# Retention in a fused kernel: scores and outputs in 64 by 64 tiles, decays moved from the queries to the outputs

**Profiler page.** How to read it: one execution, slowest core, us unless ns; L and a number is a source line. 1 busy time by engine, 2 the same in 40 slices (tenths; PEclk the granted TensorE clock), 3 DMA queues, 4 the chain that set the end, 5 groups by cost and what they waited for, 6 DMA issues and landing times.

```text
span 658.6 us, 10704 instructions
## 1 busy us (share of the span) xinstructions
PE 650.1 (99%) x4092; PEld 570.9 (87%) x4092; DVE 406.0 (62%) x682; ACT 266.8 (41%) x502; POOL 302.7 (46%) x229
## 2 busy tenths in 40 slices
PE   7999999999999999999999999999999999999998
PEld 5888888888888888999999999999999999999896
DVE  4769786075175177037666766666666666666666
ACT  1344567256166156134333433343333333333331
POOL 3549057547477226416644544356445422222232
PEclk7999999999999999999999999999999999999999
DMA  8996402762883707043454444754444458544412
GB/s 331 409 405 259 130 0 120 286 250 79 316 311 126 302 1 288 0 172 127 201 204 175 177 176 177 260 187 176 176 180 189 202 184 311 206 201 201 182 64 97
DMA packets 31010, 129.04 MB, mean 196 GB/s; under 512 B 2800, under 2 KB 12272, under 8 KB 22768
## 3 DMA queue, kind: packets, MB, share of 16 engines
q1 hardware_dynamic: 30528, 128.01, 50.5%
q10 hardware_dynamic: 432, 0.36, 0.2%
HBM read 100.57 MB, written 27.79 MB: 195 GB/s over the span
## 4 chain that ended last, share of the span: by engine, by line
PE 89%; POOL 4%; DMA 3%; DVE 1%; ACT 1%; issue 1%; SPq 0%; ACTq 0%; POOLq 0%
PE psum L1181 30%; PE psum L1157 26%; PE psum L1064 13%; PE psum L1095 12%; PE psum L1038 2%; PE psum L1002 2%; PE psum L1077 2%; DMA o_by_pair<-outs 1%; POOL win L486 1%; DMA qk<-qk 1%; PE psum L1032 1%; POOL pieces L516 1%; POOL qk L482 1%; PE psum L1016 1%; DMA outs_raw<-w_out 1%
## 5 line engine op out<-in xcount | busy, mean ns | idle before, releaser
L557 POOL TENSOR_TENSOR gs<-gate,gs 128x384 fp32r<-128x384 f32 x96 | 117.4, 1223 | 221.6 <-ACT gs L732 221.6
L1181 PE MATMUL psum<-o_ring,gs 128*128 128x512 f32 (+1 forms) x870 | 200.6, 389 | 0.0
L1181 PEld LDWEIGHTS psum<-o_ring,gs 128*128 128x128 f32 x870 | 162.3, 188 | 32.7
L1157 PE MATMUL psum<-toks,w_ring 128*128 128x384 f32 x1008 | 179.4, 335 | 0.1
L1157 PEld LDWEIGHTS psum<-toks,w_ring 128*128 128x128 f32 x1008 | 175.9, 188 | 2.2 <-ACT kept L710 0.5
L1064 PE MATMUL psum<-win,xs 128*128 128x512 f32 x432 | 103.2, 394 | 0.3 <-DVE xs L808 0.3
L1064 PEld LDWEIGHTS psum<-win,xs 128*128 128x128 f32 x432 | 79.8, 188 | 16.6 <-DVE xs L808 0.5
L917 DVE TENSOR_TENSOR psum<-psum,kept 128x384 f32<-128x384 f32 x47 | 26.6, 566 | 103.1 <-PE psum L1157 103.1
L732 ACT ACTIVATE gs<-gate 128x384 fp32r<-128x384 f32 x96 | 50.4, 525 | 97.3 <-DVE gate L929 97.3
L1095 PE MATMUL psum<-lnT,wout 128*128 128x512 f32 x384 | 88.3, 390 | 0.0
L1095 PEld LDWEIGHTS psum<-lnT,wout 128*128 128x128 f32 x384 | 71.9, 188 | 14.9
(11 more groups left out here) (81 smaller groups left out, 626.8 us busy)
## 6 DMA issues: line engine op xcount, KB each, us to landing
w_ring<-w_by_pair SPq DMA_DIRECT2D x24, 1792.0 KB, 8.8
o_ring<-o_by_pair SPq DMA_DIRECT2D x24, 1024.0 KB, 4.8
w_by_pair<-pieces SPq DMA_DIRECT2D x8, 1792.0 KB, 7.6
kv<-kv SPq DMA_DIRECT2D x16, 512.0 KB, 9.2
o_by_pair<-outs SPq DMA_DIRECT2D x8, 1024.0 KB, 9.9
qk<-qk SPq DMA_DIRECT2D x15, 512.0 KB, 8.3
out<-acc SPq DMA_DIRECT2D x17, 256.0 KB, 6.8
outs_raw<-w_out SPq DMA_DIRECT2D x8, 512.0 KB, 5.6
```

The lines of the kernel that those rows point to most:

```text
L557: pool.tensor_tensor(gs[i % 2][q][:, 1, :], gate[:, n % 2], gs[i % 2][q][:, 0, :].bitcast(F32), ALU.subtract).then_inc(gate_lo, 1)
L1157: last = pe.matmul(bank, w_ring[j][:, w, a, k, :], toks[g % 2][:, t, b, k, :], start=(first and k == 0 and (w, t) == (0, 0)), stop=(last_o ...
L1181: last = pe.matmul(ps_o[(m + part) % 4][:, to], gs[j][q][:, x, cols], o_ring[j][:, w, c, to], start=(c == 0 and (x, w) == (0, 0)), stop=(c ...
```

**Starting point.**

- time, median of 3 runs: 658.53 us (658.35 to 658.99)
- profiled execution: 660.52 us, its span 658.6 us
- busy: TensorE matmuls / weight loads: 650.1 us (99%) / 570.9 us (87%)
- busy: VectorE / ScalarE / GpSimd: 406.0 / 266.8 / 302.7 us
- retention, first scores of tile (0, 1) to the first matmul of the next layer: 11.01 to 69.67 us
- granted clock, 0 to 11 / 11 to 15 / 15 to 30 us: 0.94 / 0.50 / 0.95
- VectorE busy in 42.7 to 57.6 us / GpSimd: 13.74 / 13.26 us of 14.90

**Computes.**

```python
scores = scale * np.matmul(q, k.transpose(0, 1, 3, 2))
gamma = 1.0 - 2.0 ** (-5.0 - np.arange(H, dtype=np.float32))
pos = np.arange(S)
rel = pos[:, None] - pos[None, :]
Dmat = np.where(rel >= 0, gamma[:, None, None] ** rel[None, :, :], 0.0)
ret = scores * Dmat[None, :, :, :]
attn_out = np.matmul(ret, v).astype(np.float32)
x = attn_out.transpose(0, 2, 1, 3).reshape(B * S, H * D)
x = _moe_ref(x=x, **moe_kwargs)
return _moe2_ref(x=x, **moe2_kwargs)
```

**Patch.** Scores are made per half of the keys (64 by 64 tiles of TensorE); the second half of the keys is only multiplied with the second half of the queries. The masked scores times the values are contracted in two halves of 64 rows, each row half into a bank of its own; ScalarE copies one bank (`keep_half`), VectorE adds the other to it and multiplies by the decay of the queries (`keep_x`). So the queries enter the scores as loaded. The decay of the values moves from VectorE to GpSimd, but for the first tile. The decay table is loaded behind tile (0, 1), the table of masks grows, one warm-up matmul goes, and 1536 columns of PSUM are cleared at the start. On the host the halves of keys and values are exchanged for odd pairs.

```diff
--- before.py
+++ after.py
@@ -60,8 +60,10 @@
 BANK = 512
 
 TILE_SLOTS = 8
-WARM = 3
-TABLES = P + NT * PAIRS + NT * HEADS
+WARM = 2
+HALF = P // 2
+MASKS = 2 * P + 3 * HALF
+TABLES = MASKS + NT * PAIRS + NT * HEADS
 
 
 def decay_tables():
@@ -72,11 +74,17 @@
     q = np.repeat(q.reshape(PAIRS, 2, 1, SEQ), HDIM, axis=2).reshape(PAIRS, P, SEQ)
     steps = gamma[:, None] ** (P * np.arange(NT))[None, :]
     steps = np.repeat(steps.reshape(PAIRS, 2, 1, NT), HDIM, axis=2).reshape(PAIRS, P, NT)
+    exchanged = np.arange(P).reshape(2, HALF)[::-1].ravel()
+    q[1::2], steps[1::2] = q[1::2][:, exchanged], steps[1::2][:, exchanged]
     v = np.ones((NT * P, HEADS))
     v[:SEQ] = gamma[None, :] ** -pos[:, None].astype(np.float64)
     v[SEQ:SEQ + TAIL] = v[FULL * P:SEQ]
+    v = v.reshape(NT, P, PAIRS, 2)
+    v[:, :, 1::2] = v[:, exchanged, 1::2]
     v = v.reshape(NT, P, HEADS).transpose(1, 0, 2)
-    mask = np.triu(np.ones((P, P)))
+    whole, half = np.triu(np.ones((P, P))), np.triu(np.ones((HALF, HALF)))
+    upper, lower = np.concatenate([half, 0 * half]), np.concatenate([0 * half, half])
+    mask = np.concatenate([whole, whole[exchanged], upper, lower, upper], axis=1)
     f = lambda a: np.ascontiguousarray(a, dtype=np.float32)
     q = q[:, :, :P].transpose(1, 0, 2).reshape(P, PAIRS * P)
     tables = np.concatenate([mask, steps.transpose(1, 2, 0).reshape(P, NT * PAIRS), v.reshape(P, NT * HEADS)], axis=1)
@@ -171,9 +179,10 @@
         v_tails_s = [at(f"v_tail{j}", c + j * DM, [DM]) for j in range(2)]; c += 2 * DM
         qdec = at("qdec", c, [PAIRS * SEQ]); c += PAIRS * SEQ
         tables = at("tables", c, [TABLES]); c += -(-TABLES // 8) * 8
-        mask = tables[:, 0:P]
-        qsteps = tables[:, P:P + NT * PAIRS].rearrange("p (t c) -> p t c", t=NT)
-        vdec = tables[:, P + NT * PAIRS:TABLES].rearrange("p (t c) -> p t c", t=NT)
+        mask, mask_tail = tables[:, 0:2 * P].rearrange("p (b q) -> p b q", b=2), tables[:, 2 * P:MASKS].rearrange(
+            "p (b q) -> p b q", b=3)
+        qsteps = tables[:, MASKS:MASKS + NT * PAIRS].rearrange("p (t c) -> p t c", t=NT)
+        vdec = tables[:, MASKS + NT * PAIRS:TABLES].rearrange("p (t c) -> p t c", t=NT)
         ret = at("ret", c, [2, 2, PAIRS, P]); c += 2 * 2 * PAIRS * P
         ret_tail = at("ret_tail", c, [2, 2, PAIRS, TAIL]); c += 2 * 2 * PAIRS * TAIL
         STATES = 3
...
@@ -274,18 +283,18 @@
 
             return b * NT + t
 
-        def q_made(b, t):
-
-            return step(b, t) + 2
-
         def v_made(b, t):
 
             return step(b, t) + 1 - (b + t // FULL) // 2
 
-        def rows_at(b, t):
-
-            r0 = b % 2 * TAIL if t == FULL else 0
-            return slice(r0, r0 + SEQ_TILES[t][1])
+        def key_parts(b, t):
+
+            return ((0, 0, b % 2),) if t == FULL else ((0, 0, 0), (HALF, HALF, 1))
+
+        def half_of(at, p):
+
+            r = (at + p) % 2
+            return slice(r * HALF, (r + 1) * HALF)
 
         def place(b, t):
 
@@ -377,6 +386,8 @@
                 for t in range(FULL):
                     if (b, t) != (0, 0):
                         load_tile(b, t)
+                    if (b, t) == (0, 1):
+                        sp.dma_start(qdec[:, 0:PAIRS * P], q_decay).then_inc(qdec_in, 16)
                 load_qk(b, FULL)
                 if b == 0:
                     load_tail_values(0)
...
@@ -463,23 +474,21 @@
 
         @block.gpsimd
         def _(pool):
-            def decayed(b, t):
-                t0, nq = SEQ_TILES[t]
-                q = qk_of(b, t)[:, 0].rearrange("p c q -> p (c q)")
+            def decayed_values(b, t):
+
                 if (b, t) == (0, 0):
-                    half = 2 * nq
-                    pool.wait_ge(first_dec, 16)
-                    pool.wait_ge(first_in, 16)
-                    pool.tensor_tensor(q[:, 0:half], q[:, 0:half], qdec[:, 0:half], ALU.mult).then_inc(q_ready, 1)
-                    pool.wait_ge(qdec_in, 16)
-                    pool.wait_ge(qk_in[0], 16)
-                    pool.tensor_tensor(q[:, half:2 * half], q[:, half:2 * half], qdec[:, half:2 * half],
-                                       ALU.mult).then_inc(q_ready, 1)
+                    pool.wait_ge(tables_in, 16)
+                    pool.wait_ge(v_ready, 1)
                     return
-                if b == 0:
-                    pool.wait_ge(qdec_made, t)
-                pool.wait_ge(*qk_landed(b, t))
-                pool.tensor_tensor(q, q, qdec[:, PAIRS * t0:PAIRS * (t0 + nq)], ALU.mult).then_inc(q_ready, 1)
+                if t < FULL:
+                    pool.wait_ge(*kv_landed(b, t))
+                elif b % 2 == 0:
+                    pool.wait_ge(tail_in[b // 2], 16)
+                else:
+                    return
+                v = values(b, t, slice(0, DM)).rearrange("p (h c) -> p h c", h=HEADS)
+                dec = vdec[:, t, :].unsqueeze(2).to_broadcast([P, HEADS, HDIM])
+                pool.tensor_tensor(v, v, dec, ALU.mult).then_inc(v_ready, 1)
 
             def lo_win(k):
                 pool.wait_ge(win_hi, k + 1)
@@ -488,7 +497,7 @@
 
             for b in range(BATCH):
                 for t in range(NT):
-                    decayed(b, t)
+                    decayed_values(b, t)
                     if (b, t) in WIN_LO_AT:
                         lo_win(WIN_LO_AT.index((b, t)))
 
@@ -564,9 +573,6 @@
 
         @block.scalar
         def _(act):
-            half = 2 * P
-            act.dma_start(qdec[:, 0:half], q_decay[:, 0:half]).then_inc(first_dec, 16)
-            act.dma_start(qdec[:, half:2 * half], q_decay[:, half:2 * half]).then_inc(qdec_in, 16)
             act.dma_start(tables[:], const_tables).then_inc(tables_in, 16)
 
 
@@ -578,13 +584,12 @@
                     act.wait_ge(out_done, step(*divmod(u - STATES, UPDATES)) + 2)
                 act.activation(state[:, u % STATES, :], ps_update, ACT.Copy).then_inc(state_ready, 1)
 
-            def keep_x(b, t):
+            def keep_half(b, t):
                 t0, nq = SEQ_TILES[t]
                 i = step(b, t)
                 act.wait_ge(out_done, i + 1)
-                act.activation(acts[:, :, b * SEQ + t0:b * SEQ + t0 + nq].rearrange("p (c b) q -> p c b q", c=2),
-                               ps_out0[i % 2][:, :, 0:2 * nq].rearrange("p b (c q) -> p c b q", c=2),
-                               ACT.Copy).then_inc(x_ready, 1)
+                act.activation(acts[:, :, b * SEQ + t0:b * SEQ + t0 + nq], ps_out0[i % 2][:, 0, 0:PAIRS * nq].rearrange(
+                    "p (c q) -> p c q", c=PAIRS), ACT.Copy).then_inc(half_kept, 1)
 
             def hi_win(k):
                 act.wait_ge(win_in[k], 16)
@@ -593,20 +598,24 @@
             def hi_wout(k):
                 if k == 0:
                     act.wait_ge(consts_in, 16 * 2)
+                if k % 4 == 0:
+
+                    act.wait_ge(out_done, step(BATCH - 1, k // 4 + 2) + 1)
                 act.wait_ge(wout_in[k // 2], 16)
                 act.activation(wout[:, 0, k, :], wout_raw[:, k, :], ACT.Copy, scale=gln[:, k:k + 1]).then_inc(wout_hi, 1)
 
-            act.wait_ge(zeroed, 5)
+            act.wait_ge(zeroed, 4)
             act.activation(st(0, VAR), minus_half[:], ACT.Copy)
             for b in range(BATCH):
                 for t in range(NT):
                     if (b, t) != (0, 0):
-                        keep_x(*divmod(step(b, t) - 1, NT))
+                        keep_half(*divmod(step(b, t) - 1, NT))
                     if t < UPDATES:
                         keep_state(b, t)
                     if (b, t) in WIN_HI_AT:
                         hi_win(WIN_HI_AT.index((b, t)))
-            keep_x(BATCH - 1, NT - 1)
+
+            keep_half(BATCH - 1, NT - 1)
 
             def hi_pair(p, which):
                 hi, raw = w_block(p, 0)[which]
@@ -761,8 +770,7 @@
         def _(dve):
             dve.memset(zeros[:], 0.0).then_inc(zeroed, 1)
             dve.memset(ps_update, 0.0).then_inc(zeroed, 1)
-            dve.memset(ret_tail[TAIL:P, 0], 0.0).then_inc(zeroed, 1)
-            dve.memset(ret_tail[0:TAIL, 1], 0.0).then_inc(zeroed, 1)
+            dve.memset(psum[:, 0:3 * BANK], 0.0).then_inc(zeroed, 1)
             dve.memset(minus_half[:], -0.5).then_inc(zeroed, 1)
 
             def decay_of(t):
@@ -772,29 +780,44 @@
                                   qsteps[:, t, :].unsqueeze(2).to_broadcast([P, PAIRS, nq]),
                                   ALU.mult).then_inc(qdec_made, 1)
 
-            def decayed_values(b, t):
-                if t < FULL:
-                    dve.wait_ge(*kv_landed(b, t))
-                elif b % 2 == 0:
-                    dve.wait_ge(tail_in[b // 2], 16)
-                else:
-                    return
-                v = values(b, t, slice(0, DM)).rearrange("p (h c) -> p h c", h=HEADS)
-                dec = vdec[:, t, :].unsqueeze(2).to_broadcast([P, HEADS, HDIM])
+            def first_values():
```

(102 more changed lines are left out.)

**Estimate beforehand.** The prediction took TensorE to set the retention's pace. Gains of 2.4 + 1.3 + 1.2 us less 1.2 us for VectorE gave 3.7 us, less 1 us for waits on ScalarE's copy: 655.8 us predicted, between 652.5 and 660.0.

**Outcome.** New time over old: 1.0235, so slower.

The changed kernel took 674.63 us (673.84 to 675.74) against 658.53 us (657.82 to 659.37) of the kernel before: 1.0235 times as long, 95% interval 1.0221 to 1.0250. The profiled execution took 674.92 us, its span is 673.1 us, 14.5 us above that of before. The first matmul of the next layer starts at 81.92 us instead of 69.67: 12.25 us of the 14.5 are lost in the retention, 2.25 us behind it. (The profiled execution of before, 660.52 us, ran at a granted TensorE clock of 0.50 from 11 to 15 us and is one of its longer ones; by the medians the loss is 16.1 us.)

A forecast was written before the change was run, and what follows sets the result against it.

The forecast's parts named there:

- The tiles cost between 0.08 us more and 0.46 us less a step: TensorE's retention step: scores, state product and outputs in small tiles; 0.15 us gain taken, 2.4 us over 16 full steps.
- TensorE sets the pace: Retention: the chain of waits runs through TensorE's scores, state outputs, score outputs and update with hardly a gap.
- The price list: TensorE's matmul prices in the retention: eight 64 by 64 matmuls take 0.60 us with 128 columns, 0.39 with 64.
- The decays of the queries go off the path: Before the scores: the first decay (1.28 us) and the one behind the weight splits (1.70) leave, counted 1.3 + 1.2 us.
- VectorE loses 1.2 us in batch 0: Batch 0: the decay table brings VectorE from 2.7 to 3.4 us a step, above TensorE's 3.2; 1.2 us lost.
- 1 us more by waiting for ScalarE's copy: Retention outputs: 1 us taken off the 3.7 us gain for VectorE's waits on ScalarE's copy.
- The strongest way to slower: Retention: copy, add and multiply make VectorE the pace, about 3.5 us a step, about 661 us; slower overall 0.19.
- A microsecond won here reaches the end: Retention to kernel end: what follows is TensorE's too, so time won in the retention should reach the end.

**Why the prediction was wrong.**

The main cause: the small tiles raise TensorE's listed instructions (matmuls and weight loads) from 128 to 192 in a full step, and while data loads fill the DMA, to about 60 us, TensorE's instructions arrive at about 251 per 6.3 us, 25 ns each. The kernel before used 251 in 6.5 us, just at that rate, and paid two pauses of 0.6 us. The changed kernel could use up a block in 3.8 to 4.7 us and then stood for up to 2.6 us in the middle of a run of equal matmuls, with no other engine's result missing; in all TensorE's pauses of this kind came to 16.8 us, against 1.4 us before. Cutting the loads of batches 2 and 3 and of the weights, with every TensorE instruction in place, started the next layer at 70.5 us instead of 81.9; putting the tiles back, with all the new work of ScalarE and VectorE in place, started it at 69.45 us and gave 661.2 us; adding instructions alone to the kernel before moved it from 69.67 to 77.19 us and the time from 658.34 to 669.31 us.

Point by point:

- *The tiles cost between 0.08 us more and 0.46 us less a step, 0.15 us less was taken.* As a price of fed matmuls this was too cautious: 0.57 us less was measured (0.83 + 0.44 + 0.87 us for 1.09 + 0.60 + 1.02). What failed is the step from prices to time: "TensorE sets the pace" was read as if its instructions were always there. The price list had no term for bringing them, and this term alone outweighed all the others.
- *The decays of the queries go off the path, 1.3 + 1.2 us.* They do leave the chain, but by TensorE's waits 2.5 us was too much: in the kernel before, its waits for them came to 0.8 us, the longest 0.4 (1.2 us in one wait in the kernel with only more matmuls):

```profile
PE psum L1002 <- POOL qk L482: 0.8, 2, 0.4
```

With the tiles put back the scores of batch 1 started at 21.52 us instead of 24.64, but that lead is mostly the granted clock of 0.50 from 11 to 15 us in the profiled execution of before. The kernel with only more matmuls, at a clock of 1.00 there and with its decays still on GpSimd, was at these scores at 21.79 us.
- *VectorE loses 1.2 us in batch 0, and 1 us more by waiting for ScalarE's copy.* (By the forecast's own figures, 3.4 us for 3.2 over five steps, the first is 1.0.) Without the tiles the forecast's terms leave a gain of 0.3 us (1.3 + 1.2 - 1.2 - 1); the kernel with the tiles put back lost 2.3 us against 658.9. Most of that has a place: from the scores of batch 1 to the next layer it took 47.93 us for the 45.03 of before, with TensorE equally busy (43.24 and 43.21 us). There the chain goes over copy, addition and mask at the end of each batch (33.8 to 36.4, 49.0 to 51.6, 65.2 to 68.8 us). TensorE stood 4.7 us in this stretch for 1.8: 3.2 us in pauses inside runs (1.4 before), the other 1.5 us waiting for VectorE's masked scores (before, 0.4 us for GpSimd's queries).
- *The strongest way to slower was VectorE's chain, 661 us.* That is near what the kernel with the tiles put back took, but by luck: there the main loss is gone, and of the 4.7 us that TensorE still stood only 1.5 us were waits for VectorE. The measured 674.6 us had another cause.
- *A microsecond won here reaches the end.* So does a microsecond lost, and some more: behind the retention another 2.25 us went. 1.6 us of it is a wait of TensorE ahead of matmuls of the first layer at 202.02 us, which was 0.3 us before:

```profile
PE psum L1087 <- DVE xs L831: 1.9, 1, 1.9
```

The chain to it runs over a store and a load of the last layer's weights, which took 8.42 and 6.41 us,

```profile
176.36 8.42 DMA o_by_pair<-outs
...
186.29 6.41 DMA outs_raw<-w_out
```

where they took 7.79 and 5.43 us before:

```profile
163.99 7.79 DMA o_by_pair<-outs
...
173.29 5.43 DMA outs_raw<-w_out
```

Up to the start of that store the two kernels are still 12.37 us apart. Why the transfers took longer is not shown. The first loads of these weights now wait for VectorE's last multiplication and are issued 1.5 us after the next layer's start (83.41 against 81.92 us), where before it was 0.05; but the first store of the weights starts 12.34 us later than before (122.21 and 109.87 us), so that delay is gone by then.

The measured loss of 16.1 us is 1.6 us above the 14.5 us of the spans, because the profiled execution of the kernel before was itself 2.0 us over its median. The likely place is its start, at the lower clock: of 13 more executions of that kernel, the eight with a mean granted clock of 1.00 took 657.9 to 659.5 us, the five below that 659.3 to 660.7.

**What to carry to other kernels.**

While transfers fill the DMA, TensorE's instructions are a budget of their own: here 251 matmul instructions and weight loads per 6.3 us, so that a finer tiling which shortens every matmul run can lengthen the kernel. Before splitting matmuls, count the instructions per microsecond in the stretch where the DMA share (the mean busy share of the 16 DMA engines) is near 1, and look in the chain of waits for "issue" in the middle of a run of equal matmuls: two such pauses of 0.6 us in the kernel before showed that it already ran at the edge. Small tiles belong where the DMA is idle; there the pause at a block's end was 0.5 us or less here.

**What the runs showed of the hardware.**

- A block of about 251 of TensorE's instructions came every 6.2 to 6.5 us nearly throughout, in the kernel before, the changed one and the one with only more instructions, as long as the DMA share was near 1 (the last period was 6.8 and 7.3 us in the latter two). Its packet took 1.0 to 1.1 us and started 3.8 to 4.2 us after the restart before it; after the restart at 60.09 us, while the DMA share fell from 0.72 to 0, the next one started within 1.6 us. At a share of 0.5 and less the pause was 0.23 to 0.50 us. With 248 GB/s at a share of 1.00 it was still 2.4 us. Issuing a tile's loads one tile later left the period at 5.6 to 6.8 us.
- Some pauses cost more than their length: after the pause that ended at 60.09 us the granted clock was 0.59 from 60.2 to 62.0 us and 0.50 from 62.2 to 63.8 us, the lower of its two levels (1.2 of 2.4 GHz), and a run of outputs at 62.1 us took 1.71 us instead of 0.87. It did not fall after each: after the pause that ended at 34.38 us it was 1.00.
- Sixteen matmuls in 64 by 64 tiles with 128 columns ran in 0.87 us when they followed equal tiles, where eight by themselves had been read at 0.60.
